# Moving the forget-gate computation of a fused scan and MLP from VectorE to ScalarE

**Profile.** One profiled execution on the slowest core, in us unless ns is written; L12 is line 12 of the kernel. 1 busy time (PEld: TensorE's weight loads), 2 busy tenths in 40 slices (PEclk: granted clock), 3 DMA queues, 4 the chain that ended last, 5 costly groups with the idle time before them and its releaser, 6 DMA issues.

```text
span 1004.8 us, 12906 instructions
## 1 busy us (share of the span) xinstructions
PE 990.6 (99%) x4372; PEld 821.4 (82%) x4372; DVE 823.4 (82%) x1170; ACT 710.8 (71%) x1208; POOL 222.0 (22%) x154
## 2 busy tenths in 40 slices
PE   8999999999999999999999999999999999999997
PEld 6877888888888888888888888888888888888886
DVE  6898898887898888788788789788878878887665
ACT  5756667767767777777776777777777777677665
POOL 2488024003113111211401311311121140131000
PEclk8999999999999999999999999999999999999999
DMA  6203002102100110110110110011011011001001
GB/s 246 80 0 102 22 22 64 48 14 64 42 22 23 41 63 22 43 63 6 59 46 17 64 43 22 22 42 64 21 42 64 4 61 42 1 1 42 1 1 43
DMA packets 13522, 42.38 MB, mean 42 GB/s; under 512 B 1424, under 2 KB 2192, under 8 KB 13456
## 3 DMA queue, kind: packets, MB, share of 16 engines
q1 hardware_dynamic: 13456, 41.56, 12.2%
HBM read 29.10 MB, written 12.45 MB: 41 GB/s over the span
## 4 chain that ended last, share of the span: by engine, by line
PE 94%; DVE 4%; ACT 1%; issue 1%; DMA 0%; SPq 0%; DVEq 0%
PE y_ps L946 16%; PE y_ps L947 16%; PE y_ps L948 16%; PE x_ps L928 8%; PE x_ps L929 8%; PE x_ps L930 8%; PE v_ps L928 4%; PE v_ps L930 4%; PE v_ps L929 4%; PE z_ps L930 2%; PE z_ps L929 2%; PE z_ps L928 2%; PE y_ps L910 1%; PE y_ps L911 1%; PE y_ps L912 1%; DVE g_lo L786 1%
## 5 line engine op out<-in xcount | busy, mean ns | idle before, releaser
L724 DVE TENSOR_TENSOR g_lo<-g,g_hi 128x512 fp32r<-128x512 f32 (+1 forms) x352 | 271.9, 773 | 45.8 <-ACT g_hi L501 45.1
L946 PE MATMUL y_ps<-g_hi,w_out_hi 128*128 128x512 f32 (+1 forms) x704 | 274.2, 389 | 1.6 <-DVE g_lo L724 1.6
L947 PE MATMUL y_ps<-g_lo,w_out_hi 128*128 128x512 f32 (+1 forms) x704 | 273.3, 388 | 0.0
L948 PE MATMUL y_ps<-g_hi,w_out_lo 128*128 128x512 f32 (+1 forms) x704 | 273.2, 388 | 0.0
L501 ACT CAST g_hi<-g 128x512 fp32r<-128x512 f32 (+1 forms) x352 | 209.0, 620 | 16.9 <-DVE g L719 16.7
L946 PEld LDWEIGHTS y_ps<-g_hi,w_out_hi 128*128 128x128 f32 x704 | 132.1, 188 | 31.0 <-ACT y_sb L511 2.3
L948 PEld LDWEIGHTS y_ps<-g_hi,w_out_lo 128*128 128x128 f32 x704 | 132.1, 188 | 26.7
L947 PEld LDWEIGHTS y_ps<-g_lo,w_out_hi 128*128 128x128 f32 x704 | 132.2, 188 | 26.4
L492 ACT ACTIVATE g<-z_ps,half 128x512 f32<-128x512 f32 (+1 forms) x88 | 60.5, 687 | 57.6 <-DVE z_ps L702 56.4
L492 ACT ACTIVATE g<-v_ps,half 128x512 f32<-128x512 f32 (+1 forms) x88 | 60.4, 687 | 55.7 <-DVE v_ps L714 55.7
L708 DVE TENSOR_TENSOR h_sb<-v_ps,h_sb 128x512 f32<-128x512 f32 (+1 forms) x88 | 60.5, 688 | 34.7 <-PE v_ps L930 33.4
(11 more groups left out here) (152 smaller groups left out, 1860.9 us busy)
## 6 DMA issues: line engine op xcount, KB each, us to landing
z_sb<-in_z SPq DMA_DIRECT2D x21, 512.0 KB, 3.5
x_sb<-in_x SPq DMA_DIRECT2D x21, 512.0 KB, 4.4
out_y<-y_sb SPq DMA_DIRECT2D x9, 1024.0 KB, 4.2
w_out_raw<-in_w_out SPq DMA_DIRECT2D x8, 256.0 KB, 6.9
w_in_raw<-in_w_in SPq DMA_DIRECT2D x6, 256.0 KB, 6.3
out_y<-y_sb SPq DMA_DIRECT2D x3, 512.0 KB, 2.6
z_sb<-in_z SPq DMA_DIRECT2D x2, 480.0 KB, 4.1
x_sb<-in_x SPq DMA_DIRECT2D x2, 480.0 KB, 4.2
```

What stands on the lines that cost most here:

```text
L724: nc.vector.tensor_tensor(g_lo[:, u, 0:n], g[:, u, 0:n], g_hi[:, u, 0:n].bitcast(F32), ALU.subtract).then_inc(g_lo_ready[u], 1)
L946: nc.tensor.matmul(out, w_out_hi[:, f, at], g_hi[:, u, 0:n], start=opens, stop=False)
L947: nc.tensor.matmul(out, w_out_hi[:, f, at], g_lo[:, u, 0:n], start=False, stop=False)
L948: return nc.tensor.matmul(out, w_out_lo[:, f, at], g_hi[:, u, 0:n], start=False, stop=closes)
```

**Starting point.**

- median of 3 executions: 1006.84 us (1006.45 to 1007.01)
- the profiled execution: 1006.84 us, span 1004.8 us
- TensorE busy: 990.6 us (99%)
- VectorE busy: 823.4 us (82%)
- ScalarE busy: 710.8 us (71%)
- GpSimd busy: 222.0 us (22%)
- chain that ended last: PE 94%, DVE 4%, ACT 1%, issue 1%
- gate on VectorE, L678: 22 instructions, 742/746/1667 ns (shortest, median, longest)

**Reference program.**

```python
sig = 1.0 / (1.0 + np.exp(-f_logit))
f = lower_bound + (1.0 - lower_bound) * sig
i = 1.0 - f
for t in range(S):
    h = f[:, t] * h + i[:, t] * x[:, t]
    y[:, t] = h
...
h = y @ w_in                        # 12160 x 256 @ 256 x 2048
g = h * np.clip(h + 3.0, 0.0, 6.0) / 6.0
out = g @ w_out                     # 12160 x 2048 @ 2048 x 256
```

**Change tried.**

`make_gate` is taken out of VectorE's program and put into ScalarE's, as an Identity activation with a per-partition scale and a bias tile of ones. It computes the same and signals the same semaphore. In the head it stands at the same steps as before (`i == 13` and `i == 17`). In the block loop it stood on VectorE ahead of `gate_h(q, C11, n)` in blocks 0 (1 for tile 0) and 3; on ScalarE it stands in the same blocks behind `clip_lower(q, C22, n)` and ahead of `copy_y(t - 1, FIRST, 0)` and `clip_lower(q, C12, n)`.

```diff
--- before.py
+++ after.py
@@ -58,8 +58,9 @@
         one_minus_lb = sb("one_minus_lb", [P, K])
         lb_minus_one = sb("lb_minus_one", [P, K])
         half = sb("half", [P, 1])
+        one = sb("one", [P, 1])
         carry = sb("carry", [P, B, K])
-        sb("pad", [P, ROW - (SMALL_FROM + 5 * 32) % ROW], U8)
+        sb("pad", [P, ROW - (SMALL_FROM + 6 * 32) % ROW], U8)
 
         w7_hi = sb("w7_hi", [P, BLOCKS, PRODUCTS, P], F32R)
         w7_raw = sb_under("w7_raw", [P, BLOCKS, PRODUCTS, P])
@@ -466,6 +467,12 @@
                     act.wait_ge(t4_ready, t + 1)
                 nc.scalar.copy(packed(operand_hi(t, o), n), source_of(o, n)).then_inc(op_hi_ready[o], 1)
 
+            def make_gate(t, k):
+                n = 2 * half_span(t)
+                act.wait_ge(drive_ready[k], t + 1)
+                nc.scalar.activation(z_sb[:, k, 0:n], z_sb[:, k, 0:n], ACT.Identity, bias=one[:],
+                                     scale=lb_minus_one[:, k:k + 1]).then_inc(gate_ready[k], 1)
+
             def copy_p1(q, n):
                 act.wait_ge(p1_ready, q + 1)
                 nc.scalar.copy(h_sb[:, C11, 0:n], x_ps[:, q % 2, 0:n]).then_inc(p1_copied, 1)
@@ -551,7 +558,7 @@
             head_round_op(1)
             round_w_out(0)
             round_w4(3)
-            act.wait_ge(constants_ready, 3)
+            act.wait_ge(constants_ready, 4)
             for v in range(HEAD):
                 head_clip(v)
                 if v > 0:
@@ -572,11 +579,14 @@
                 if i == 10:
                     make_sig(0, 1)
                 if i == 13:
+                    make_gate(0, 0)
                     round_sums(0)
                 if i == 15:
                     round_sums(1)
                 if i == 16:
                     round_op(0, A11_B11)
+                if i == 17:
+                    make_gate(0, 1)
                 if i == 18:
                     head_copy_y(0, 0)
                     round_op(0, S1_T1)
@@ -638,6 +648,10 @@
                 clip_lower(q, C22, n)
                 if q == 0:
                     round_s3(2)
+                if j == (0 if t > 0 else 1) and more:
+                    make_gate(t + 1, 0)
+                if j == 3 and more:
+                    make_gate(t + 1, 1)
                 if j == 4 and beyond:
                     make_sig(t + 2, 0)
                 if j == 6 and beyond:
@@ -672,12 +686,6 @@
                 nc.vector.scalar_tensor_tensor(x_sb[:, k, 0:n], z_sb[:, k, 0:n], one_minus_lb[:, k:k + 1],
                                                x_sb[:, k, 0:n], ALU.mult, ALU.mult).then_inc(drive_ready[k], 1)
 
-            def make_gate(t, k):
-                n = 2 * half_span(t)
-                dve.wait_ge(drive_ready[k], t + 1)
-                nc.vector.tensor_scalar(z_sb[:, k, 0:n], z_sb[:, k, 0:n], lb_minus_one[:, k:k + 1], 1.0,
-                                        ALU.mult, ALU.add).then_inc(gate_ready[k], 1)
-
             def scan(t, k, h):
                 b, n = (t + 1) % B, half_span(t)
                 if h == FIRST:
@@ -727,11 +735,12 @@
             nc.vector.memset(op_hi_even[:, 0, 0:WARM_N].bitcast(F32), 0.0).then_inc(warm_ready, 1)
             nc.vector.memset(carry[:], 0.0).then_inc(carry_ready, B * K)
             nc.vector.memset(half[:], 0.5).then_inc(constants_ready, 1)
+            nc.vector.memset(one[:], 1.0).then_inc(constants_ready, 1)
             dve.wait_ge(lb_loaded, 16)
             nc.vector.tensor_scalar(one_minus_lb[:], lb_sb[:], -1.0, 1.0,
                                     ALU.mult, ALU.add).then_inc(constants_ready, 1)
             nc.vector.tensor_scalar(lb_minus_one[:], lb_sb[:], 1.0, None, ALU.subtract).then_inc(constants_ready, 1)
-            dve.wait_ge(constants_ready, 3)
+            dve.wait_ge(constants_ready, 4)
             dve.wait_ge(carry_ready, B * K)
             def rest_of_w4(j):
                 dve.wait_ge(w4_hi_ready, j + 1)
@@ -811,16 +820,12 @@
                     head_keep_carry()
                 if i == 12:
                     make_drive(0, 0)
-                if i == 13:
-                    make_gate(0, 0)
                 if i == 14:
                     scan(0, 0, FIRST)
                 if i == 15:
                     scan(0, 0, SECOND)
                 if i == 16:
                     make_drive(0, 1)
-                if i == 17:
-                    make_gate(0, 1)
                 if i == 18:
                     scan(0, 1, FIRST)
                 if i == 19:
@@ -838,10 +843,6 @@
                 add_c11(q, n)
                 if q > 0:
                     rest_of_g(q - 1, C12, half_span((q - 1) // BLOCKS))
-                if j == (0 if t > 0 else 1) and t + 1 < TILES:
-                    make_gate(t + 1, 0)
-                if j == 3 and t + 1 < TILES:
-                    make_gate(t + 1, 1)
                 gate_h(q, C11, n)
                 add_c22(q, n)
                 rest_of_g(q, C11, n)
```

**Estimate beforehand.** The prediction took TensorE to bound the kernel and summed 1006.8 us plus 5.4 us of waits in tiles 1 to 9 minus 1.5 us in the head to 1010.7 us, range 1006.5 to 1014.5 us.

**Effect.** New time over old: 1.0081, so slower.

| | before | after |
|---|---|---|
| median | 1006.45 us (1005.34 to 1007.01) | 1014.78 us (1013.46 to 1015.12) |
| the profiled execution, span | 1006.84 us, 1004.8 us | 1013.79 us, 1011.6 us |
| TensorE busy | 990.6 us (99%) | 995.0 us (98%) |
| VectorE busy | 823.4 us | 806.3 us |
| ScalarE busy | 710.8 us | 730.1 us |

The change makes the kernel slower: the ratio is 1.0081, 95% interval 1.0067 to 1.0093, or about 8.3 us by the medians. The work went where it was sent: 17 us less on VectorE, 19 us more on ScalarE.

The account below looks back on a forecast made before the run.

Parts of the forecast that it names:

- the place: Block 0 of tiles 1 to 9: the gate delays the copy of y, so TensorE waits there, about 0.6 us each.
- the length: Gate on ScalarE: one pass over 1024 columns, claimed to take 1.045 us.
- Step 1: Steady tiles: TensorE busy all 81.00 us of 81 us, so relieving VectorE gains only in the head.
- Step 2: Block 0: the gate's whole 0.95 us passes through clip, VectorE and next clip; about 0.6 us remains after the copy.
- Step 3: Block 3: the shift of ScalarE's queue by about 0.95 us is absorbed.
- Step 4: Gate on ScalarE: 1.045 us by the sigmoid of 1024 columns; less overlap, the queue moves by about 0.95 us.
- the term of 5.4 us: Block 0 of tiles 1 to 9: TensorE waits about 0.6 us in each, 9 x 0.6 us lost.
- Step 5: Head, between 60 and 80 us: two gates off VectorE give back 1.5 us, of at most about 1.9 us.

**Why the prediction was half right: the place held, the length did not.**

**The main cause.** The kernel got slower, 1006.45 to 1014.78 us, because the gate of block 0 was put on ScalarE ahead of work that TensorE waits for within the same few microseconds: clips, and the copies that free the memory in which the next partial sums (x_ps) and the results of the down projection (y_ps) are built. TensorE, which before lost 0.1 us in the step from block 0 to block 1 and nothing in the others of a full tile, loses 0.81 us more in that one step of each of nine tiles, 7.3 us in all (10.30 to 11.11 us from block 0 to block 1). It is neither ScalarE's load nor the gate's length as such: with all 22 gates kept on ScalarE but put 4.3 us earlier in the block, into its own waits, the kernel took 1005.59 us, a ratio of 0.9993 (0.9984 to 1.0002) to the kernel before. With only the gates of block 0 (in tile 0 of block 1) given back to VectorE it took 1006.42 us, a ratio of 1.0002 (0.9992 to 1.0011).

**Step 1, TensorE bounds the steady tiles, so VectorE's relief gains nothing there: right, but the head is not the only place where TensorE waited for VectorE.** VectorE fell by 17 us of busy time, and no step of the changed kernel's full tiles became shorter by more than 0.01 us. In block 3 of tile 0, though, TensorE had waited 0.57 us for an addition of VectorE behind the gate. With the gates earlier on ScalarE that step fell from 9.80 to 9.36 us; the prediction had no term for it.

**Step 2, the delay passes from the gate through the clip, VectorE's gating and addition, and the next clip: right.** The prediction had the whole shift of the queue arrive at the clip of v_ps and about 0.3 us of it be lost before the copy. The trace shows 1.14 us at the clip and 0.84 us at the copy, so 0.3 us was lost, as forecast. The prediction named one stop, for the second copy of y in block 1; TensorE stops three times on the way there, but the lateness of that last copy, 0.81 us, is what the step loses.

**Step 3, block 3 absorbs it: right but for crumbs.** 0.02 to 0.03 us in each of tiles 1 to 9. In tile 0, most of whose blocks take 9.75 us, the step grew by 0.26 us: the wait for VectorE went, and a longer one for ScalarE came.

**Step 4, the length of the gate: here the prediction failed.** The prediction took 1.045 us from the sigmoid of the same size, and so forecast a stop of 0.6 us in each of nine tiles. The sigmoid has constants for scale and bias; the gate has two per-partition operands, and took 1.229 us. Run with constants in both places, the gate took 1.046 us and the step lost 0.65 us, close to the forecast of 0.6 us; with the real operands it lost 0.81 us. So the term of 5.4 us measured 7.3 us; of the 1.9 us between them 1.4 us (9 x 0.16) are the gate's length, and the rest is the stop of 0.65 us rounded to 0.6. The trace of the kernel before could have told it: the clip, which reads a bias tile, takes 0.69 us for 512 columns of PSUM where a plain copy of as much takes 0.59 us. The Trainium skill, "ScalarE: Activation LUTs", section "What ACT_TABLE_LOAD costs", gives 186 ns and 0.833 ns a column for an activation with constants, about 93 ns more for each such operand and about 93 ns of overlap of neighbours; by it the gate would be estimated at 186 + 853 + 186 = 1225 ns. The traces agree: 91 and 92 ns for an operand, and a queue moved by 1.13 us for 1.229 us of length.

**Step 5, the head gives back 1.5 us: wrong in size, it gave 0.3 us.** The prediction took TensorE's idle time between 60 and 80 us, 1.9 us, as nearly all recoverable. With only the head's gates moved, that kernel gained 0.32 us on the kernel before between 52 and 103 us of the traces, and the time was 1006.30 us, ratio 0.9996 (0.9987 to 1.0006). In the changed kernel VectorE did get ahead; the next wait took the gain. These two lines are ScalarE's rounding of the weight sums before the change and after it:

```profile
78.08 1.15 ACT L442 CAST w_hi<-w_raw 128x1152 fp32r<-128x1152 f32 x1 [2.48 <-POOL w_raw L318]
```

```profile
77.25 1.16 ACT L443 CAST w_hi<-w_raw 128x1152 fp32r<-128x1152 f32 x1 [4.47 <-POOL w_raw L319]
```

ScalarE arrives earlier and waits 2 us longer for GpSimd, and the clips stand behind it in the queue. The rounding starts 0.83 us earlier, which is no more than the 0.92 us by which the changed kernel's trace led ahead of any moved gate. With only the head's gates moved the picture is the same: the rounding starts 0.45 us later than before in a trace that was 0.34 us late from the start. That this wait took the gain is read from the traces; no run moved it.

**The sum.** By the traces the block loop lost 7.97 us and the head gave 0.31 us, so 7.7 us in all; the medians differ by 8.3 us, and the interval of the ratio reaches from 6.7 to 9.4 us. The start of the kernel differs from run to run: in the six profiled runs the clip that the kernel before starts at 52.06 us starts between 51.14 and 52.56 us, before a moved gate has run. The forecast was 1006.8 + 5.4 - 1.5 = 1010.7 us. With the block loop's and the head's true sizes it would have been 1006.8 + 8.0 - 0.3 = 1014.5 us; of the 8.0 us, 7.3 are block 0 and 0.7 the small steps, most of them of block 3, which the prediction put at nothing. So the forecast was short by 1.9 us in block 0, by 1.2 us in the head and by 0.7 us in the small steps. The measured 1014.78 us lies 0.3 us above the range, whose end of 1014.5 us the prediction did not work out from its terms.

**What to carry to other kernels.**

An instruction of 1.23 us, moved to an engine with 29% of its time free, cost 0.81 us at one place of the block and nothing that the runs can show at another. What decides is what stands behind it in that engine's queue. Look for the wait that it can fill (here 0.82 us for an addition of VectorE and 0.61 us for a product of TensorE, shortly after each other), and for the next release of the saturated engine with no slack before it. Take the length of a moved instruction from a row with the same kinds of operands, not only the same shape.

**What the runs showed of the hardware.**

A per-partition operand of an activation cost 0.09 us here, the same at two widths: in the changed kernel the gate, with two of them, is longer than the sigmoid, with none, by 0.185 us at 1024 columns (1.229 against 1.044) and by 0.186 us at 960 (1.192 against 1.006, the shortest of each). With the gates earlier in the block the same gate took 1.249 us; why it is 0.02 us longer there is open.

A stop cost TensorE more than the late start. In the undisturbed stretch matmuls of 512 columns start every 0.227 us. At the three stops of the changed kernel the first matmul starts 0.53, 0.26 and 0.42 us after the one ahead of it, which is 0.53 us late in all, and the third starts 0.56 to 0.58 us after the first instead of 0.45, another 0.12 us or so at each stop. Together that is 0.9 us against the undisturbed pace, of which the kernel before had lost 0.1. The granted clock is 1.00 in these stretches, which is 2.4 GHz, so this isn't the clock. What the further 0.12 us is made of, no run shows.
